# Attention, a two-layer MLP and an eight-expert MLP in one program: later count steps and a split last block in the routing

### Which function is being tuned?

```python
state = f[:, :, t, :, None] * state + einsum('bhd,bhe->bhde', k[:, :, t], v[:, :, t])
y[:, :, t] = einsum('bhd,bhde->bhe', q[:, :, t], state)         # attention; x = y as 3072 rows of 384
h = x @ w_in; x = maximum(0.01 * h, h) @ w_out                  # first MLP, 384 -> 2048 -> 384

logits = x @ w_gate                                             # 3072 x 8
for idx in argsort(-logits.flatten()):
    tok, e = idx // E, idx % E
    if assigned[tok] >= 0 or counts[e] >= cap: continue         # cap = 3072 / 8 = 384
    assigned[tok] = e; counts[e] += 1
for e in range(E):
    mask = assigned == e
    out[mask] = maximum(x[mask] @ w1[e], 0) @ w2[e]             # 384 -> 1024 -> 384
```

### What does the change do?

The gap in slots between a phase's choice (`choose` on VectorE) and its first count on TensorE goes from six to nine, in each of the seven phases. The block `place`, which VectorE did in one go at step `base`, is cut into seven pieces: `place` (slots of the tokens), `split_slot`, `hot_tiles` and four `hot_rows`; the last step, `permute`, is moved. The operations are the same ones. All steps behind move back by three slots a phase: `permute` goes from slot 339 to slot 364 of 384.

```diff
             for p in range(EXPERTS - 1):
-                for gap, step in ((3, "choose"), (6, "count0"), (1, "ways0"), (5, "count1"), (1, "ways1"),
+                for gap, step in ((3, "choose"), (9, "count0"), (1, "ways0"), (5, "count1"), (1, "ways1"),
                                   (5, "count2"), (1, "ways2"), (5, "count3"), (1, "ways3"), (5, "count4"),
                                   (1, "ways4"), (5, "rank"), (4, "fill")):
                     at += gap
                     yield at, step[:-1] if step[-1].isdigit() else step, p, int(step[-1]) if step[-1].isdigit() else 0
-            for gap, step in ((3, "last"), (6, "base"), (18, "permute")):
+            for gap, step, n in ((3, "last", 0), (6, "base", 0), (3, "slot", 0), (3, "tile", 0), (3, "hot", 0), (3, "hot", 1),
+                                 (3, "hot", 2), (3, "hot", 3), (4, "permute", 0)):
                 at += gap
-                yield at, step, EXPERTS - 1, 0
+                yield at, step, EXPERTS - 1, n
@@
                 link(nc.vector.tensor_reduce(slot, tiles_first(upto), AX.X, ALU.add))
+
+            def split_slot():
+
                 link(nc.vector.tensor_copy(slot_int, slot))
                 ts(slot_bits, slot_int, P - 1, None, ALU.bitwise_and)
                 link(ts(slot_tile_bits, slot_int, P.bit_length() - 1, None, ALU.logical_shift_right))
                 nc.vector.tensor_copy(slot_tile, slot_tile_bits)
                 link(nc.vector.tensor_copy(slot_row, slot_bits))
+
+            def hot_tiles():
+
                 link(tt(tile_hot, column[:, 0:TT].unsqueeze(1).to_broadcast([P, TT, TT]),
                         slot_tile.unsqueeze(2).to_broadcast([P, TT, TT]), ALU.is_equal))
                 tt(tile_hot_start, tile_hot, tile_start.unsqueeze(2).to_broadcast([P, TT, TT]), ALU.mult)
                 ts(tile_hot_row, tile_hot, row, None, ALU.mult).then_inc(tile_hot_ready, 1)
-                for part in range(4):
-                    g = slice(part * TT // 4, (part + 1) * TT // 4)
-                    tt(row_hot[:, g, :], column.unsqueeze(1).to_broadcast([P, TT // 4, P]),
-                       slot_row[:, g].unsqueeze(2).to_broadcast([P, TT // 4, P]), ALU.is_equal).then_inc(hot_ready, 1)
+
+            def hot_rows(part):
+
+                g = slice(part * TT // 4, (part + 1) * TT // 4)
+                tt(row_hot[:, g, :], column.unsqueeze(1).to_broadcast([P, TT // 4, P]),
+                   slot_row[:, g].unsqueeze(2).to_broadcast([P, TT // 4, P]), ALU.is_equal).then_inc(hot_ready, 1)
```

More of the change, by code:

```diff
@@ L1332, in _ @@
                         place()
+                    elif step == "slot":
+                        split_slot()
+                    elif step == "tile":
+                        hot_tiles()
+                    elif step == "hot":
+                        hot_rows(n)
                     elif step == "permute":
```

### What does the profiler show before the change?

One profiled execution on the slowest core, in us unless ns is written; L12 is line 12 of the kernel. 1 busy time (PEld: TensorE's weight loads), 2 busy tenths in 40 slices (PEclk: granted clock), 3 DMA queues, 4 the chain that ended last, 5 costly groups with the idle time before them and its releaser, 6 DMA issues.

```text
span 896.8 us, 16824 instructions
## 1 busy us (share of the span) xinstructions
PE 851.1 (95%) x6389; PEld 755.3 (84%) x6389; DVE 491.8 (55%) x1270; ACT 372.5 (42%) x826; POOL 227.4 (25%) x226
## 2 busy tenths in 40 slices
PE   6879999999999999999999999999899999999995
PEld 4667777777777787888988898989899999999995
DVE  8256667665665664544788888888512222222120
ACT  5354555454544543443323433323223454444431
POOL 5810000000000000120000000000005777777741
PEclk9969999999999999999999999999899999999998
DMA  7833444443434423664454444434314454455510
GB/s 216 229 119 114 137 141 123 138 137 119 138 120 145 140 89 110 227 212 126 135 173 117 148 146 130 132 96 127 97 57 144 144 185 163 145 171 179 163 58 26
DMA packets 59976, 123.69 MB, mean 138 GB/s; under 512 B 8336, under 2 KB 37392, under 8 KB 59904
## 3 DMA queue, kind: packets, MB, share of 16 engines
q1 hardware_dynamic: 44928, 75.82, 29.5%
q0 software_dynamic: 10368, 41.89, 13.0%
q10 hardware_dynamic: 4608, 5.02, 2.0%
HBM read 83.37 MB, written 34.60 MB: 132 GB/s over the span
## 4 chain that ended last, share of the span: by engine, by line
PE 78%; DVE 11%; DMA 3%; ACT 2%; ACTq 2%; issue 2%; SPq 1%; POOL 0%; DVEq 0%; POOLq 0%
PE ps_h L1420 14%; PE ps_h L1422 12%; PE ps_h L1421 12%; PE ps_heads L1365 4%; PE ps_heads L1420 3%; PE ps_heads L1422 3%; PE ps_heads L1421 3%; PE ps_gate L1469 2%; PE ps_u L1420 2%; DVE g_lo L1112 2%; PE ps_gate L1420 2%; PE ps_u L1422 2%; PE ps_u L1421 2%; PE ps_y L1392 2%; PE ps_gate L1422 2%
## 5 line engine op out<-in xcount | busy, mean ns | idle before, releaser
L1420 PE MATMUL ps_h<-x_hi,w_hi 128*128 128x384 f32 x576 | 206.9, 359 | 9.2 <-DVE x_lo L1087 8.7
L1421 PE MATMUL ps_h<-x_lo,w_hi 128*128 128x384 f32 x576 | 194.5, 338 | 0.0
L1422 PE MATMUL ps_h<-x_hi,w_lo 128*128 128x384 f32 x576 | 194.4, 337 | 0.0
L1420 PEld LDWEIGHTS ps_h<-x_hi,w_hi 128*128 128x128 f32 x576 | 108.9, 189 | 42.1 <-issue 26.0
L1092 DVE TENSOR_TENSOR w_raw<-ps_h,w_raw 128x384 f32<-128x384 f32 x128 | 71.2, 556 | 122.0 <-ACT w_raw L889 121.7
L918 ACT ACTIVATE g_hi<-qk 128x384 fp32r<-128x384 f32 x128 | 67.1, 525 | 166.7 <-PE ps_h L1422 90.7
L717 POOL DMA_DIRECT2D g_kept<-w_raw x64 | 34.7, 542 | 330.4 <-DVE w_raw L1092 330.4
L889 ACT ACTIVATE w_raw<-ps_h 128x384 f32<-128x384 f32 x128 | 62.5, 488 | 117.0 <-PE ps_h L1422 116.8
L1421 PEld LDWEIGHTS ps_h<-x_lo,w_hi 128*128 128x128 f32 x576 | 109.2, 190 | 0.0
L1422 PEld LDWEIGHTS ps_h<-x_hi,w_lo 128*128 128x128 f32 x576 | 109.1, 189 | 0.0
L763 POOL TENSOR_TENSOR w_lo<-w_raw,w_hi 128x1536 fp32r<-128x1536 f32 x28 | 97.9, 3510 | 38.2 <-ACT w_hi L962 38.0
(11 more groups left out here) (218 smaller groups left out, 1696.9 us busy)
## 6 DMA issues: line engine op xcount, KB each, us to landing
g_kept<-w_raw POOLq DMA_DIRECT2D x64, 384.0 KB, 2.9
qk<-g_kept SPq DMA_DIRECT2D x64, 384.0 KB, 3.2
w_raw<-w SPq DMA_DIRECT2D x32, 768.0 KB, 4.6
qk<-qkf SPq DMA_DIRECT2D x64, 144.0 KB, 2.9
vals<-v SPq DMA_DIRECT2D x32, 144.0 KB, 3.7
qk<-qkf SPq DMA_DIRECT2D x60, 72.0 KB, 2.3
x_rows<-cum_rel POOLq DMA_DIRECT2D x21, 192.0 KB, 4.2
xT<-y_pair ACTq DMA_DIRECT2D x48, 72.0 KB, 3.5
```

What stands on the lines that cost most here:

```text
L1420: nc.tensor.matmul(to, a_hi, b_hi, start=start, stop=False)
L1421: nc.tensor.matmul(to, a_hi, b_lo, start=False, stop=False)
L1422: last = nc.tensor.matmul(to, a_lo, b_hi, start=False, stop=stop)
```

### How fast was the old version?

| | before |
|---|---|
| median of 3 runs | 898.58 us (895.99 to 899.0) |
| the profiled execution: own time | 898.55 us |
| its span, first to last instruction | 896.8 us |
| mean granted TensorE clock over the span | 0.982 of full |
| PE busy | 851.1 us, 95% |
| DVE busy | 491.8 us, 55% |
| ACT busy | 372.5 us, 42% |
| chain that ended last | PE 78%, DVE 11%, DMA 3% |

### What was expected?

TensorE was taken to set the down phase's time, losing some to VectorE. Waits and low clock, 3.7 + 3.8 + 2.5 + 1.7 = 11.7 us, less 1.7 us for what stays, gave 888.6 us, range 885.5 to 893.0 us.

### What happened to the run time?

Change in run time: -1.3%.

| | before | after |
|---|---|---|
| median of 10 runs each | 899.54 us (895.71 to 903.17) | 887.88 us (884.66 to 894.06) |
| ratio, 95% interval | | 0.9867 [0.9845, 0.9889] |
| the profiled execution: own time | 898.55 us | 887.44 us |
| its span | 896.8 us | 885.7 us |
| mean granted clock over the span | 0.982 | 0.988 |

The change makes the kernel 1.33% faster, about 12 us (from 10.0 to 13.9 us by the interval). VectorE and ScalarE do the same work; TensorE loses less time to waits and less to a low clock. In every trace here the clock is granted at one of two levels, 1.00 (2.4 GHz) or 0.50 (1.2 GHz); a value between them is a stretch that has both.

What follows compares the result with a forecast made beforehand.

Steps and rivals of the forecast that it cites:

- The wait behind the last block: Down phase: one product's 3.8 us wait for `g_lo` behind VectorE's undivided last block should go, plus 2.5 us of low clock.
- The waits for the choice: Six of seven first counts wait for the chosen tokens; 3.7 us should go, with 1.7 us of low clock.
- The deduction: 1.7 us taken off the gain for what stays: the permute step may wait a little, some later counts wait already.
- The clock: Low granted clock behind both stalls, 0.50 over 5 us (2.5 us) and 0.66 over 5 us (1.7 us), expected back.
- The slack of the permutation: Permutation comes about 13 us later, but its first reader idles 27.57 us, so some 14 us of slack are left.
- The strongest way to the other side: TensorE waits some 4 us for permutation or `g_lo`, clock falls 5 us, counts' waits move on: about 899 us.

### Why was the prediction right?

**The main cause.** TensorE, which sets the time of this phase, had to wait for VectorE in too many places: 9.3 us of idle time in the down phase before, 4.0 us after. The other half of the gain came from how a wait ends: the clock was lower behind the longest waits, 4.5 us by the mean clock of all runs, and each wait delays the next start by 0.17 us more than its idle time, about 1.0 us in all. These are estimates; with the 5.3 us of idle time they make 10.8 us, and the trace has 11.05 us. The trace divides the 11.05 us into 6.6 us at the end of the phase, where VectorE's last block was cut up, and 4.3 us in the seven routing phases, where the first count comes three slots later (0.2 us lies ahead of them). With the split alone the kernel was 0.83% faster [0.53, 1.14], with the later count alone 0.71% [0.40, 1.02], with both 1.33%.

**The wait behind the last block (forecast 3.8 us and 2.5 us for the clock, measured 6.6 us).** Right. The same stretch was 6.35 us shorter with the split alone. VectorE held the rests of g back while it did the last block in one go, and a product waited 3.8 us for one. Cut in seven, with a rest of g between any two row comparisons, no product waits for a rest, and the clock is 1.00 from 630 to 665 us.

**The waits for the choice (forecast 3.7 us and 1.7 us for the clock, measured 4.3 us).** Right in mechanism, too large in size. The waits for the choice fell from 3.7 to 0.4 us, since 1.56 us more between choice and count is above the longest wait of 1.3 us. With the same three slots put ahead of the choice they stayed at 3.1 us, and no gain could be told. But part moved on by one step: the waits of the ways step, the small product behind each count that reads VectorE's flag of the full experts (`flag_full`), grew from 1.0 to 3.2 us. They lie in the fourth and fifth of the seven phases: 1.57 us up to 518.5 us, 1.45 us up to 549.5 us and 0.16 us at 554 us. The trace after shows what VectorE does at the second one. The count is complete soon after 547 us, but `flag_full` stands behind three rests of g and two rests of the expert's weights (L1121), which VectorE does only from 494 to 554 us:

```profile
546.82 0.56 DVE L1113 TENSOR_TENSOR g_lo<-qk,g_hi 128x384 fp32r<-128x384 f32 x1
547.30 0.55 DVE L1121 TENSOR_TENSOR w_lo<-w_raw,w_hi 128x384 fp32r<-128x384 f32 x1
547.77 1.02 DVE L1113 TENSOR_TENSOR g_lo<-qk,g_hi 128x384 fp32r<-128x384 f32 x2
548.71 0.55 DVE L1121 TENSOR_TENSOR w_lo<-w_raw,w_hi 128x384 fp32r<-128x384 f32 x1
549.27 0.17 DVE L1223 TENSOR_SCALAR_CACHE_REDUCE log_f<-ps_k 32x8 bf16<-32x8 f32 x1
```

The distance from the fourth to the fifth first count gained 0.1 us only: before, it held the longest wait for the choice (1.28 us), and after, the ways step's 1.57 us. The next one gained 0.3 us: its low clock had gone, but the wait of 1.45 us had come. The first and the third distance, with no such wait, gained 1.2 and 1.4 us. A kernel with these weight rests elsewhere was not tried.

**The deduction (forecast 1.7 us for waits that stay; the sum 10.0 us against about 12 us).** Its size was near, its place was not, and that is luck. The permute step was to wait and did not; the ways step did, 2.2 us more than before, and 0.4 us of the waits for the choice stayed. Against it stood a gain that the forecast had left out: a wait costs more than its idle time. Before the fifth count the list has 1.28 us, but the count starts 1.45 us later than it would have by the spacing of the matmuls, which start every 0.17 us while one lasts 0.33 us. Six waits fewer are worth 1.0 us by this estimate, which is what the sum lacks against the trace's 11.05 us. Against the timed runs it lacks 2 us, and their interval, 10.0 to 13.9 us, just reaches it.

**The clock (forecast 4.2 us in all).** Right as far as the runs can tell. The recorded mean clock was 0.9822 over 26 runs of the kernel before and 0.9870 over 10 of the kernel after. The time lost to it, estimated as (1 - clock) x span, is 16.0 against 11.5 us, 4.5 us less. (Part of both figures costs nothing: in the last 6 to 8 us the clock is low and TensorE does nothing. The difference is what counts.) Each half has its share: 13.4 us with the later count alone (5 runs), 12.5 us with the split alone (6 runs), and 16.1 us, as before, with the three slots ahead of the choice (10 runs). Among the runs of before the time follows the clock: 896.38 us at 0.986, 904.62 us at 0.978, about 1 us for 0.001.

That the low clock has a price of its own and is not a mark of the wait was tested on the kernel before with fillers, matmuls whose result nobody reads, in the two long waits. Held 4.3 us longer than by the waits, TensorE was not slower (0.9984 [0.9965, 1.0004]): the clock stayed at 1.00 behind them and gave back about 5.7 us. With fillers just as long as the waits the trace was 3.3 us shorter in the stretches behind them, but the timed ratio was 0.9991 [0.9975, 1.0006]; the mean clock gained 2.3 us there. So the size of the price is known only as some 2 to 6 us. Chance has a part in a single trace: before, the clock was also low at 205 us, in the up phase, behind a wait of 2.04 us that the change leaves alone, and after the same wait in the kernel after it was 1.00.

The Trainium skill, page "TensorE: Matmul & The Clock Gate", Part 1, says that the clock is halved when the array has been idle and comes back with work. The traces agree in direction: the three waits of 3.8 us were each followed by a clock of 0.50 to 0.66 over 5 us, and with fillers in the waits it stayed at 1.00. Behind waits of 1.3 to 2.0 us it fell in some traces and not in others.

**The slack of the permutation (forecast about 14 us left).** Right: it was ready at 646.75 us and first read at 659.84 us, 13.1 us later. Before, these were 644.79 and 670.89 us, 26.1 us apart; the forecast took GpSimd's idle time of 27.57 us for this slack, which is 1.5 us too much and does not matter here. That idle time did not change (27.39 us after).

**The strongest way to the other side (the steps pushed back fall into worse places, and the time stays at 899 us).** One part of it came true: of the 3.3 us by which the waits for the choice fell, 2.2 us came back in the next step, in two of the seven phases. No wait for the permutation or for a rest of g came, and the clock did not fall.

### What carries over to other kernels?

Where two engines walk one list, a step whose result the other engine reads belongs as many slots ahead of its reader as its whole chain takes, and a long block belongs cut into pieces shorter than the buffered lead of the work behind it; here both cost nothing, as the last result still came ahead of its reader. Count a wait of the limiting engine with what follows it, the later start and the low clock, but take the clock's share from the mean over many executions and not from one profile. After such a move look at the next step of the chain: what is left of the wait is found there.

### What did the runs show of the hardware?

Behind a wait of 1.3 to 2.0 us TensorE's clock may fall or not, with nearly the same instructions around it. It fell behind 1.28 us in the kernel before (0.66 over 5 us), behind 1.28 us in the kernel with the split alone (0.69 over 5 us), and behind 1.45 us in the kernel with the later count alone (0.61 over 3 us). It stayed at 1.00 behind 1.27 us with the slots ahead of the choice, behind 1.57 us in the kernel with the later count alone, and behind 1.45 us and 1.57 us in the kernel after. Behind one and the same wait of 2.04 us in the up phase it fell in two of the seven traces, among them the kernel before (first stretch), and not in the kernel after (second):

```profile
205.00:210.00 5.00, 5.00 (x27) 4.30 (x28) 3.19 (x7) 1.63 (x5) 0.54 (x1) 0.66 0.30 108
207.00:212.00 5.00, 5.00 (x36) 4.36 (x36) 4.25 (x10) 1.56 (x4) 0.54 (x1) 1.00 0.48 156
```

Behind 3.8 us it fell in all three traces that have such a wait.

A matmul of 128 fp32 columns, with fp32 weights, stands in the trace as two records and takes 0.22 us at full clock (66 records for 33 matmuls in the overlong fill, 0.111 us from one start to the next). A rate read from such a group is that of a record, not of an instruction in the source.
